# Bucketed attention and MLP: hash products with the planes stationary, codes spread by DMA

## The diff under test

The hash swaps its operands: the planes (padded to 32 columns) are stationary, in four column tiles of TensorE, each of which gets 192 of the 768 columns of queries and keys and writes 32 partitions of one PSUM bank. VectorE turns that into bits (`make_bits`), one product with a small matrix of powers of two makes the bucket codes (`bucket_codes`), and VectorE copies them to SBUF in 8 partitions (`copy_codes`). All heads but the first go to DRAM and back by broadcast; head 0's codes are spread by TensorE and read by VectorE from PSUM (`first_one_hot`). Heads 1 and 2 are hashed earlier, head 1 from a buffer of its own. The query one-hot takes the form with an accumulated minimum, and both one-hots of the loop move one step forward. Filler products (`warm`), whose results nothing reads, run ahead of and between the first hashes.

```diff
+        planes = put("planes", [P, QUAD], F32)
+        place = put("place", [P, G * 2], BF16)
+        bits = [put(f"bits{s}", [P, W], BF16) for s in range(2)]
+        codes = [put(f"codes{s}", [P, W], BF16) for s in range(2)]
...
             def spread_row(hh, s, more):
-                sp.wait_ge(buckets, hh + 1)
-                sp.dma_start(code_rows[bass.ds(hh, 1), :].rearrange("a (p n) -> p (a n)", p=P),
-                             cols[:, s, :, :].rearrange("p a t -> p (a t)")).then_inc(row_out, 16)
+                sp.wait_ge(buckets, hh)
+                sp.dma_start(code_rows[bass.ds(hh, 1), :].rearrange("a (p n) -> p (a n)", p=2 * G),
+                             codes[s][0:2 * G, :]).then_inc(row_out, 16)
                 if more:
                     load_qk(hh + 1)
-                sp.wait_ge(row_out, ROW_START + 16 * (hh - 1))
+                sp.wait_ge(row_out, ROW_START + 16 * hh)
                 passed(sp)
-                sp.wait_ge(coded, 2 * (hh - 1))
+                sp.wait_ge(coded, 2 * hh)
                 sp.dma_start(rows[s][D:P, :], code_rows[bass.ds(hh, 1), :].to_broadcast([P - D, 2 * S])).then_inc(row_in, 16)
...
-            load_qk(0, first=True)
+            sp.dma_start(qk_raw[:, :], qkT[0:1, :, :].rearrange("a r n -> (a r) n")).then_inc(qk_in, 16)
             sp.wait_ge(planes_clear, 1)
             for a in range(2):
                 sp.dma_start(planes[a * D:(a + 1) * D, a * NB:(a + 1) * NB], proj).then_inc(planes_in, 16)
             sp.dma_start(cst[:, :], consts).then_inc(consts_in, 16)
             load_head(0, 0)
+            sp.dma_start(Pe[1][:, :], qkT[1:2, :, :].rearrange("a r n -> (a r) n")).then_inc(qk1_in, 16)
             load_v(0, 0)
             sp.dma_start(g_col[:, :], g_ln).then_inc(g_in, 16)
             load_head(1, 1)
             load_v(1, 1)
-            load_qk(1)
-            load_qk(2)
+            sp.wait_ge(hash_mm, 1)
+            sp.dma_start(qk_raw[:, :], qkT[2:3, :, :].rearrange("a r n -> (a r) n")).then_inc(qk_in, 16)
+            spread_row(1, 1, False)
             reload_head(2, 0)
...
+            def warm(count):
+                for _ in range(count):
+                    nc.tensor.matmul(bank[:, O_BANK, :], negated[:, 0:P], negated[:, 0:512], start=True, stop=True)
...
-            def hash_planes(hh, tiles):
-                if tiles[0] == 0:
-                    pe.wait_ge(qk_in, 16 * (hh + 1))
-                for t in tiles:
-                    last = nc.tensor.matmul(bank[:, MISC, 2 * t * NB:2 * (t + 1) * NB],
-                                            qk_raw[:, bass.ds(t, P, step=T)], planes[:, :], start=True, stop=True)
-                if tiles[-1] == T - 1:
-                    last.then_inc(hash_mm, 1)
-            def spread_buckets(hh, s):
-                pe.wait_ge(buckets, hh + 1)
-                for a, to in ((1, misc16), (0, o16)):
-                    for t in range(T):
-                        last = nc.tensor.transpose(to[:, t * P:(t + 1) * P],
-                                                   cols[:, s, a, t:t + 1].to_broadcast([P, P]), ident16[:, :])
-                    last.then_inc(kb_mm, 1)
+            def hash_planes(src, to):
+                for g in range(G):
+                    last = nc.tensor.matmul(bank[g * QUAD:(g + 1) * QUAD, to, 0:W], planes[:, :],
+                                            src[:, g * W:(g + 1) * W], start=True, stop=True)
+                last.then_inc(hash_mm, 1)
+            def bucket_codes(hh, s):
+                pe.wait_ge(bits_made, hh + 1)
+                nc.tensor.matmul(bank[0:2 * G, MISC, CODES_AT:CODES_AT + W], place[:, :], bits[s][:, :],
+                                 start=True, stop=True).then_inc(codes_mm, 1)
+            def spread_codes(s, a, at):
+                for g in range(G):
+                    last = nc.tensor.matmul(bank[:, at + g // 2, (g % 2) * W:(g % 2 + 1) * W],
+                                            place[:, 2 * g + a:2 * g + a + 1].to_broadcast([P, P]), bits[s][:, :],
+                                            start=True, stop=True)
+                last.then_inc(kb_mm, 1)
...
                     if first:
-                        if n == 1:
-                            spread_buckets(1, 1)
-                        if n == 3:
-                            pe.wait_ge(kb_copied, 4)
-                            hash_planes(2, range(T))
-                    elif n % T in (1, 2) and hashed:
-                        if n % T == 1:
-                            pe.wait_ge(o_scaled, START + cc0 + n // HC - 1)
-                        half = n % T - 1
-                        hash_planes(hh0 + n // T + 2, range(HC * half, HC * (half + 1)))
+                        if n == 0:
+                            pe.wait_ge(qk_in, 32)
+                            pe.wait_ge(buckets, 1)
+                            hash_planes(qk_raw, MISC)
+                        elif n == 1:
+                            bucket_codes(2, 0)
+                    elif hashed and n % T == 1:
+                        pe.wait_ge(o_scaled, START + cc0 + n // HC - 1)
+                        pe.wait_ge(qk_in, 16 * (hh0 + n // T + 2))
+                        hash_planes(qk_raw, MISC)
+                    elif hashed and n % T == 2:
+                        bucket_codes(hh0 + n // T + 2, (n // T) % 2)
                     if n % HC == 0 and n >= 2 * HC:
                         if n % T == HC and hashed:
-                            pe.wait_ge(bits_weighted, hh0 + n // T + 3)
+                            pe.wait_ge(buckets, hh0 + n // T + 2)
                         else:
                             pe.wait_ge(o_scaled, START + cc0 + n // HC - 2)
...
+            pe.wait_ge(warm_ready, 1)
+            warm(8)
             pe.wait_ge(planes_in, 32)
-            hash_planes(0, range(T))
-            pe.wait_ge(consts_in, 16)
-            pe.wait_ge(ident16_ready, 1)
-            spread_buckets(0, 0)
+            pe.wait_ge(qk_in, 16)
+            hash_planes(qk_raw, MISC)
+            pe.wait_ge(place_ready, 1)
+            pe.wait_ge(bits_made, 1)
+            spread_codes(0, 1, 4)
+            spread_codes(0, 0, 2)
+            warm(4)
+            pe.wait_ge(qk1_in, 16)
+            hash_planes(Pe[1], MISC)
+            warm(4)
             for n in range(2):
                 scores(n, 0)
-            steps(0, range(1), False, first=True)
-            pe.wait_ge(kb_copied, 2)
-            hash_planes(1, range(T))
-            steps(0, range(1, 4), False, first=True)
+            bucket_codes(1, 1)
+            steps(0, range(4), False, first=True)
             with pe.Fori(0, NP - 2) as pair:
...
-            def copy_buckets(s):
-                for a, of in ((1, misc16), (0, o16)):
-                    act.wait_ge(kb_mm, 2 * s + 2 - a)
-                    nc.scalar.activation(rows[s][D:P, a * S:(a + 1) * S], of[D:P, 0:S], ACT.Copy).then_inc(kb_copied, 1)
...
-            def q_one_hot(hh, s, copied=False):
-                if copied:
-                    dve.wait_ge(kb_copied, 2 * (s + 1))
-                    q, to = rows[s][D:P, 0:S], Q2[s][D:P, :]
-                else:
-                    dve.wait_ge(row_in, 16 * (hh - 1))
-                    q = rows[s][D:P, :].rearrange("j (p a t) -> j a t p", a=2, t=T)[:, 0]
-                    to = Q2[s][D:P, :].rearrange("j (t p) -> j t p", t=T)
+            def q_one_hot(hh, s):
+                q = rows[s][D:P, :].rearrange("j (g a n) -> j a g n", g=G, a=2)[:, 0]
+                dve.wait_ge(row_in, 16 * hh)
+                passed(dve)
                 dve.wait_ge(scores_ready, SCORES_START + T * (hh - 1))
                 passed(dve)
-                nc.vector.tensor_scalar(to, q, own[D:P, :], 1.0, ALU.not_equal, ALU.mult).then_inc(coded, 1)
-            def k_one_hot(hh, s, copied=False):
-                if copied:
-                    k = rows[s][D:P, S:2 * S].rearrange("j (t p) -> j p t", t=T)
-                else:
-                    k = rows[s][D:P, :].rearrange("j (p a t) -> j a p t", a=2, t=T)[:, 1]
-                nc.vector.tensor_scalar(KL[s][D:P, :].rearrange("j (p t) -> j p t", t=T), k, own[D:P, :], UNMATCHED,
+                dve.wait_ge(coded, 2 * hh)
+                nc.vector.tensor_scalar(Q2[s][D:P, :].rearrange("j (t g p) -> j t g p", t=T, g=G),
+                                        q.rearrange("j g (p t) -> j t g p", t=T), own[D:P, :], 3.0e38,
+                                        ALU.not_equal, ALU.min, accum_out=differ_least[D:P, :]).then_inc(coded, 1)
+            def k_one_hot(hh, s):
+                k = rows[s][D:P, :].rearrange("j (g a n) -> j a g n", g=G, a=2)[:, 1]
+                nc.vector.tensor_scalar(KL[s][D:P, :].rearrange("j (g n) -> j g n", g=G), k, own[D:P, :],
+                                        UNMATCHED, ALU.is_equal, ALU.mult).then_inc(coded, 1)
+            def first_one_hot():
+                dve.wait_ge(own_made, 1)
+                dve.wait_ge(kb_mm, 1)
```

(111 more changed lines are left out.)

## The program it belongs to

```python
q_bits = (einsum('bhsd,dk->bhsk', q, proj) > 0)      # 6 bits of each token; k_bits alike
q_bucket = sum(q_bits * 2**arange(6)); k_bucket likewise
mask = q_bucket[..., :, None] == k_bucket[..., None, :]
scores = where(mask, q @ k.T / 8, -1e9)              # 2 x 8 heads, 768 tokens, head size 64
x = concat_heads(softmax(scores) @ v)                # (2, 768, 512)
h = relu(x @ w_in); u, g = split(h)                  # 512 + 512
y = (u * (w_spatial @ layernorm(g) + b_spatial)) @ w_out
out = y + relu((layernorm(y) * g_ln) @ w_ch1) @ w_ch2
```

## Baseline

| | before |
|---|---|
| time, median of 3 | 716.25 us (716.23 to 717.16) |
| profiled execution | 717.95 us, span 716.1 us |
| granted TensorE clock | 0.995 |
| busy: PE / DVE / ACT / POOL | 97% / 51% / 42% / 43% of the span |
| chain that ended last | PE 91%, DVE 3%, issue 3%, ACT 1% |

### Its profile

How to read it: one execution, slowest core, us unless ns; L and a number is a source line. 1 busy time by engine, 2 the same in 40 slices (tenths; PEclk the granted TensorE clock), 3 DMA queues, 4 the chain that set the end, 5 groups by cost and what they waited for, 6 DMA issues and landing times.

```text
span 716.1 us, 12014 instructions
## 1 busy us (share of the span) xinstructions
PE 697.4 (97%) x3864; PEld 644.9 (90%) x3864; DVE 363.0 (51%) x812; ACT 300.5 (42%) x685; POOL 307.1 (43%) x312
## 2 busy tenths in 40 slices
PE   4999999999999999999999999999999999999998
PEld 3898899999999988899889989998899889999996
DVE  3589989989888896444551111114344551111113
ACT  2567788887878887331231111111241241111110
POOL 5847777777555631600024444441300014444441
PEclk9899999999999999999999999999999999999999
DMA  6333444544423200200001221113100002221112
GB/s 203 112 118 111 110 118 134 143 133 117 118 88 89 90 21 24 68 22 1 0 1 59 78 69 59 59 59 114 62 1 1 0 1 60 87 59 59 59 59 88
DMA packets 20651, 51.10 MB, mean 71 GB/s; under 512 B 4496, under 2 KB 6672, under 8 KB 20624
## 3 DMA queue, kind: packets, MB, share of 16 engines
q1 hardware_dynamic: 19280, 45.25, 21.0%
q0 software_dynamic: 1344, 5.51, 2.4%
HBM read 47.56 MB, written 3.19 MB: 71 GB/s over the span
## 4 chain that ended last, share of the span: by engine, by line
PE 91%; DVE 3%; issue 3%; ACT 1%; DMA 0%; DVEq 0%; SPq 0%
PE bank L700 13%; PE bank L726 12%; PE bank L526 8%; PE bank L482 7%; PE bank L484 7%; PE bank L483 7%; PE bank L705 6%; PE bank L730 6%; PE bank L505 5%; PE bank L495 4%; PE bank L538 4%; PE bank L496 4%; PE bank L540 4%; PE bank L549 2%; DVE PTl L971 1%
## 5 line engine op out<-in xcount | busy, mean ns | idle before, releaser
L1084 DVE SCALAR_TENSOR_TENSOR Hl<-bank,Hh 128x384 fp32r<-128x384 f32 x64 | 35.7, 558 | 208.6 <-ACT Hh L857 208.5
L358 POOL TENSOR_SCALAR W1h<-w_raw 128x512 fp32r<-128x512 f32 x32 | 19.9, 622 | 278.7 <-PE bank L705 218.9
L857 ACT ACTIVATE Hh<-bank 128x384 fp32r<-128x384 f32 x64 | 31.5, 492 | 216.1 <-PE bank L705 216.1
L950 DVE TENSOR_SCALAR_CACHE_REDUCE negated<-bank 128x768 bf16<-128x768 f32 x96 | 91.9, 957 | 30.1 <-PE bank L496 28.1
L784 ACT ACTIVATE PTh<-bank 128x384 fp32r<-128x384 f32 x192 | 84.9, 493 | 40.9 <-PE bank L526 40.6
L971 DVE TENSOR_TENSOR PTl<-bank,PTh 128x384 fp32r<-128x384 f32 x192 | 97.9, 550 | 2.2 <-ACT PTh L784 1.8
L789 ACT ACTIVATE Pe<-bank,neg_max 128x768 f32<-128x768 f32 x96 | 87.1, 908 | 13.8 <-DVE negated L950 13.3
L526 PE MATMUL bank<-cst,Pe 128*128 128x128 f32 x576 | 83.3, 280 | 3.8 <-DVE PTl L971 3.7
L700 PE MATMUL bank<-XNh,W1l 128*128 128x384 f32 x256 | 86.9, 339 | 0.0
L700 PE MATMUL bank<-XNh,W1h 128*128 128x384 f32 x256 | 86.7, 339 | 0.0
L526 PEld LDWEIGHTS bank<-cst,Pe 128*128 128x128 f32 x576 | 68.6, 143 | 12.9 <-DVE PTl L971 4.2
(11 more groups left out here) (120 smaller groups left out, 1418.6 us busy)
## 6 DMA issues: line engine op xcount, KB each, us to landing
w_raw<-w_ch SPq DMA_DIRECT2D x32, 512.0 KB, 3.5
qk_raw<-qkT SPq DMA_DIRECT2D x16, 384.0 KB, 4.4
q_raw<-qqT SPq DMA_DIRECT2D x16, 384.0 KB, 4.7
k_raw<-kkT SPq DMA_DIRECT2D x16, 384.0 KB, 5.2
v_raw<-v SPq DMA_DIRECT2D x16, 192.0 KB, 4.2
out<-X SPq DMA_DIRECT2D x12, 256.0 KB, 2.0
rows<-code_rows SPq DMA_DIRECT2D x14, 192.0 KB, 4.4
w_raw<-w_spT POOLq DMA_DIRECT2D x6, 384.0 KB, 3.3
```

Of the source, the lines that this page charges most:

```text
L950: nc.vector.tensor_scalar(halves(negated[:, :]), bank[:, 2 * (n % 2):2 * (n % 2) + 2, 0:C], -SCALE, 3.0e38, ALU.mult, ALU.min, accum_out=n ...
```

## Forecast, written ahead of the run

The prediction took TensorE to bound the attention stage, with VectorE becoming the second limit. From 716.2 us it took 16.5 for the loop and 4 for the start: 696 us, range 687 to 706.

## Timing with the edit

Change in run time: -2.9%.

The kernel takes 696.15 us (median of 4, 695.97 to 697.15) where the kernel before took 716.7 in the same job: a ratio of 0.9714 (95% interval 0.9697 to 0.9731), 20.5 us less. The spans of the two profiled executions differ by 22.0 us.

The account below looks back on a forecast made before the run.

Parts of the forecast that it names:

- the loop: Heads 1 to 13, hashed in the loop: 14.8 us a head instead of 16.1, 16.5 us less over 13 heads.
- the start: Start and first heads: about 1.5 us before the first score, plus earlier hashing and perhaps fillers; 4 us in all.
- What bounds, and what is removed: Attention stage: TensorE sets the pace; 2.5 us a head of hash products counts, and TensorE gains 1.1 to 2.0 us.
- the two prices: New hash products on TensorE, a head: 0.5 us if the column tiles overlap, 1.4 us if they don't.
- VectorE as the second limit: Attention heads: VectorE's work near 14.0 us a head makes it the second limit; 14.8 us a head expected.
- The query one-hot: VectorE in each head: may fall from 1511 ns to about the maximum's 957 ns, which has the accumulating form.
- the wait that was foreseen: Start: head 1's codes now cross DRAM and VectorE waits for them in order; no separate size given.
- The strongest other side: VectorE waits for each head's row and between hash and codes, 1.5 us or more beyond TensorE's gain: 719 us; slower 0.03.

## Review

### Why the prediction was right in its total, and which terms were off

The prediction said 696 us, as 716.2 less 16.5 in the loop and 4 at the start. The kernel takes 696.15. The total is right to 0.2 us because two terms err in opposite directions, which is luck: by the traces the loop (heads 1 to 13) gave 14.2 us and the start 8.5; the tail and the MLP stages took 0.7 back. (At the 1.3 us a head that 16.1 and 14.8 leave, the loop's term would also be 16.9 and not 16.5.)

**What bounds, and what is removed: right.** TensorE's hash of 2.5 us a head lay on the path. Cutting these products by two thirds in the kernel before (by five sixths for heads 1 and 2), and nothing else, took it from 715.2 to 705.7 us, nearly half of the 20.5. This is the main cause of the outcome: the hash costs 0.98 us a head now, issue gaps included, instead of 2.51. The place of VectorE's one-hots adds some 4 to 6 us (below). The new order of the start wasn't run by itself, but for its fillers; its share is read from the traces. Which of the two prices held, 0.5 us if the column tiles overlap or 1.4 if they don't, the trace tells: the eight products of 192 columns start in two groups of four, one product for each column tile. The four of a group start within 0.02 us of each other (97.32 to 97.34), the second group 0.19 us after the first, and the next full product 0.46 us after the first of the eight. So the tiles overlap. The Trainium skill says the same in "TensorEngine Tiling (Array Packing)", Key Properties: different tiles can load weights and multiply in parallel; the trace agrees. The estimate left out only the 0.17 us of issue ahead of the hash and again ahead of the codes' product. TensorE gained 1.5 us a head, within the 1.1 to 2.0 predicted.

Heads 1 to 3 gained more, 5.3 us together: before, they took 17.4 us each, TensorE was busy 16.4 to 17.1 of it, and the one-hots that GpSimd stretched held it up. The prediction's average over all heads hid this. With only the query one-hot's form changed in the kernel before, these heads gained 3.1 us.

**VectorE as the second limit: right; what it holds back, under-sized.** Predicted were 14.8 us a head, measured are 15.08 in heads 4 to 13: 0.9 us gained and not 1.3. With both one-hots cut to a part of their columns, heads take 14.38 us and TensorE is busy all the time. So of TensorE's 1.5 us some 0.6 are lost to VectorE. The step that failed is the one that read VectorE's pace from its sum. Predicted were 14.0 us of work a head; it has 14.26 (bits and codes take 0.66 us and not 0.5, the query one-hot 1.39 and not 0.96), and 15.10 pass. VectorE is not full over a head, but in its first three steps it is. There the one-hots, the bits and the copy of the codes stand between the maxima, on which the exponentials wait, and the subtractions, on which the transposes wait. In the other three TensorE is the limit, so the time isn't made up there. The waits of heads 4 to 13 show who waits (total us, times, longest): TensorE and its weight loads for the subtraction `pt_lo` (L991), in the kernel after and then in the kernel before.

```profile
PEld bank L540 <- DVE PTl L991: 9.0, 32, 0.6
...
PE bank L540 <- DVE PTl L991: 2.6, 10, 0.3
```

```profile
PEld bank L526 <- DVE PTl L971: 0.5, 3, 0.2
```

One head's VectorE timeline in the kernel after shows the queue without a gap, with the GpSimd subtraction that starts ahead of it:

```profile
109.91 1.84 POOL L369 TENSOR_TENSOR KL<-k_raw,KH 64x768 fp32r<-64x768 f32 x1
...
111.47 1.31 DVE L944 TENSOR_SCALAR_CACHE_REDUCE Q<-rows,own 64x768 fp32r<-64x768 bf16 x1
...
112.83 0.96 DVE L971 TENSOR_SCALAR_CACHE_REDUCE negated<-bank 128x768 bf16<-128x768 f32 x1
...
113.83 1.02 DVE L991 TENSOR_TENSOR PTl<-bank,PTh 128x384 fp32r<-128x384 f32 x2
...
114.76 0.35 DVE L978 TENSOR_SCALAR bits<-bank 128x192 bf16<-128x192 f32 x1
...
115.14 0.62 DVE L951 TENSOR_SCALAR KL<-rows,own 64x768 fp32r<-64x768 bf16 x1
...
115.80 0.96 DVE L971 TENSOR_SCALAR_CACHE_REDUCE negated<-bank 128x768 bf16<-128x768 f32 x1
```

From the end of the query one-hot each operation starts where the one before ends, for over 4 us. From one maximum to the next it is 2.97 us (112.83 to 115.80), in the quiet steps 2.07.

**Where the one-hots stand: left out of the prediction, and worth half of what heads 4 to 13 gained.** The diff moved them from steps 1 and 2 to 0 and 1. Put back there, with VectorE's work the same (14.21 us a head), heads 4 to 13 took 15.54 us instead of 15.08 and the kernel 701.7, 0.8% above the kernel after; 4.3 us of that stand in the loop. In step 1 bits and query one-hot then stand in one step; moved, they don't. That this pairing is the reason is a reading of the order and wasn't tested. The place fits the run with the cut hash too: with the one-hots in their old place it let only 0.4 us a head through (15.55 us).

**The query one-hot: right direction, wrong reason and size.** The prediction expected it to fall from 1.51 to about 0.96 us, the maximum's time, by its accumulating form. It fell to 1.31 + 0.08. The form isn't what shortened it: put alone into the kernel before, it took 1.64 to 1.71 us, more than the old average, and that kernel took 715.2 us as without it. The step from there to 1.31 came with the new layout of the row in DRAM and of the reads from it; no run changes the layout alone. What the form does is to make the time even. The average of before was of three levels: 2.37 us in heads 1 to 3, 1.64 to 1.74 in heads 4 to 9, and 0.95 in the last five. The first two coincide with GpSimd's subtractions for the weight pieces. So in the kernel before:

```profile
62.84 2.39 POOL L361 TENSOR_TENSOR WinL<-w_raw,WinH 128x1024 fp32r<-128x1024 f32 x1
...
63.57 2.38 DVE L933 TENSOR_SCALAR Q<-rows,own 64x768 fp32r<-64x768 bf16 x1
```

The plain one-hot starts at 63.57 us and ends 0.7 us after GpSimd's subtraction does (65.23). In the accumulating form it takes 1.29 to 1.33 us in heads 1 to 14 of the kernel after, whatever GpSimd does beside it (in the timeline above a subtraction runs until 111.75, and the one-hot begins at 111.47). With the plain form put back in the new kernel it took 2.17 us in one head and 0.84 in the next, where GpSimd's own sum grew from 0.58 to 1.08 us; the kernel took 699.0 us, 0.5% above the kernel after. The Trainium skill has the rule in "SBUF — State Buffer", Who interferes with whom: VectorE's two-port modes share a port pair with GpSimd, whoever starts first keeps it for the whole instruction, and the form of tensor_scalar that also writes its accumulator doesn't enter these modes. The traces agree that the plain form and GpSimd delay each other and that the accumulating form isn't delayed. The order they don't show as plainly: two operations of GpSimd that start after the record of the 2.17 us one-hot begins ran at their usual length, 0.58 and 0.82 us. In the new kernel the form costs 0.5 us where the plain one gets ahead of GpSimd (1.39 against 0.84 us) and saves 0.8 where it doesn't (2.17).

**The start: under-sized, 4 us forecast and 8.5 in the traces.** The first exponential came 2.5 us sooner, not 1.5: the first score started at 11.53 us, when GpSimd's split was done, as forecast, and its products ran at full pace (0.18 us apart). Without the fillers they ran at half pace and the exponential came 0.9 us later. Head 0 gave the rest, as TensorE lost two hashes of 2.7 us and a spread of 1 us. Against it stands the wait that was foreseen, for head 1's row from DRAM, here in the kernel after beside the first products:

```profile
4.87 0.77 PE L515 MATMUL bank<-qk_raw,planes 128*32 128x192 f32 x8
...
11.53 0.44 PE L508 MATMUL bank<-KH,Qs 128*128 128x384 f32 x1 [0.44 <-POOL Qs L369]
...
21.57 1.24 DVE L944 TENSOR_SCALAR_CACHE_REDUCE Q<-rows,own 64x768 fp32r<-64x768 bf16 x1 [1.58 <-DMA rows<-code_rows]
...
24.55 0.92 PE L540 MATMUL bank<-cst,Pe 128*128 128x128 f32 x6 [3.52 <-DVE PTl L991]
```

VectorE waits for the row until 21.57 us, 1.58 us, and TensorE then stands 3.52 us until the transposes' bank is free. Part of the 8.5 us is chance: TensorE ran at half pace in head 0 for different lengths in different executions (with only the one-hot's form changed in the kernel before, head 0 took 19.70 us against 21.73), and the profiled execution of the kernel before (717.95 us) was 1.3 above its median. The medians leave about 7 us for the start (20.5 - 14.2 + 0.7).

**The strongest other side** was VectorE waiting for each head's row and between hash and codes. No such wait shows after head 0. Its 719 us also doesn't follow from its words: 13 heads that lose 1.5 us beyond TensorE's gain come to some 732 to 736 us, and 719 is what waits of 1.5 us would leave against a gain of 1.27.

### What to carry to other kernels

When work is taken off the limiting engine, look at the step and not at the sum: a second engine with 6% of slack over a head (14.26 of 15.10 us) held back 0.6 of 1.5 us here, since its extras all stood in three steps of six, and moving them by one step without changing them was worth 0.46 us a head. An average of an operation's time may hide levels; list the instances beside what the neighbouring engines do at that time. A total that comes out right isn't proof of its terms: here one was 2 us too large and the other 3 to 4 too small.

### What the runs showed of the hardware that was not expected

- The granted clock doesn't tell all of TensorE's pace. In the kernel before it was 1.00 (the level of 2.4 GHz) between 13 and 19 us, while products of 384 columns started 0.32 us apart, as they do at the level of 1.2 GHz, and 0.18 later. TensorE had stood idle for 3.4 us ahead of them. With fillers before the first scores they started 0.18 us apart at once; without them 0.32 us apart again, at a granted clock of 1.00 between 13 and 15 us.
- A fall of the granted clock itself came in head 0 in seven of the eight profiles, for instance 0.50 between 33.1 and 38.8 us before, and 0.66 in the window of 25 to 30 us after, behind a stretch of 4 us in which TensorE was busy 0.48. With the one-hots cut there was the same pause (0.53 of 4 us busy) and no fall, 1.00 throughout. What decides it isn't settled by these runs.
- VectorE's one-hot of 64 x 768 from bfloat16 took 0.95 to 2.38 us in its plain form and 1.64 to 1.71 in its accumulating form with the old layout of the row, and 0.76 to 2.18 us and 1.24 to 1.33 us with the new one. Within a layout the plain form's time went with GpSimd's work beside it; the accumulating form's did not.
- Four products of 192 float32 columns, one for each column tile of 32, start within 0.02 us of each other.
